# Delta rule: four 64x64 TensorE tiles by exchanged state rows, and another order of the step

## What was changed

The state's rows of odd heads hold the two batches exchanged, so that for odd heads the products on the state use the row group of the one batch and the column group of the other; consecutive heads then use all four 64x64 tiles of the array. For this, the outputs of even and odd heads go to different PSUM banks (`ky` and `mz` are pairs of banks, `gA` takes the even and `gB` the odd heads), and the host exchanges the rows of odd heads in `kqT`. This holds for the Gram products, keys on state, y from state and the change of state; `correct` and `from_chunk` keep two tiles. In the step, keys on state move in front of the first level's T and U, both Gram halves become one block, y from state moves ahead, and the logits move in front of the second level's T and U (counted from 0); VectorE's, ScalarE's and GpSimd's orders follow. `Rs` has two buffers. The core of the diff:

```diff
@@ -121,7 +121,7 @@
         norm_r, gain_r = sb("norm_r", [P, 4 * H]), sb("gain_r", [P, 4 * H])
         kq = sb("kq", [P, KQB, H, P])
         R = sb("R", [P, 2, H, 2 * D])
-        Rs, KG = sb("Rs", [P, H, D]), sb("KG", [P, 2, H, D])
+        Rs, KG = sb("Rs", [P, 2, H, D]), sb("KG", [P, 2, H, D])
         BA = sb("BA", [P, BAB, H, P])
         Br = sb("Br", [P, 2, H, P], F16)
         T = sb("T", [P, 2, H, P], F16)
@@ -141,8 +141,10 @@
         one_hot, counts_h = sb("one_hot", [P, B, E], F16), sb("counts_h", [P, E], F16)
         added = sb("added", [P, E])
         place_i, token = sb("place_i", [P, B], I32), sb("token", [P, B], I32)
-        bX, bU, gA, gB, zb, yb, kb, mb = (ctx.enter_context(nc.psum_tensor(n, [P, 512], F32)) for n in (
-            "bX", "bU", "gA", "gB", "zb", "yb", "kb", "mb"))
+        bX, bU, gA, gB = (ctx.enter_context(nc.psum_tensor(n, [P, 512], F32)) for n in ("bX", "bU", "gA", "gB"))
+        ky, mz = (ctx.enter_context(nc.psum_tensor(n, [P, 2, 512], F32)) for n in ("ky", "mz"))
+        mb, zb = mz[:, 0], mz[:, 1]
+        K_AT, Y_AT = 0, G * D
 
         in_kq = [sem(f"in_kq{b}") for b in range(KQB)]
         in_kv, in_w = ([sem(f"in_{x}{b}") for b in range(2)] for x in ("kv", "w"))
@@ -167,7 +170,7 @@
             "routed", "one_hot_ready", "rank_full", "rank_used", "place_steps", "place_ready", "counted"))
         gated, exp_done, gate_ready, gate_stored = sem("gated"), sem("exp_done"), sem("gate_ready"), sem("gate_stored")
         ids_placed, first_ids_in, cleared = sem("ids_placed"), sem("first_ids_in"), sem("cleared")
-        halves = (slice(0, G), slice(G, H))
+        halves = (slice(0, H, 2), slice(1, H, 2))
 
         def of_blocks(ap, lev, odd):
 
@@ -181,9 +184,22 @@
 
             return slice(CH * b, CH * (b + 1))
 
-        def of_state(b):
-
-            return slice(CH * b, CH * b + D)
+        def of_state(h, b):
+
+            at = CH * (b ^ h % 2)
+            return slice(at, at + D)
+
+        def of_parity(ps, at, h):
+
+            return ps[:, h % 2, at + D * (h // 2):at + D * (h // 2 + 1)]
+
+        def by_parity(ps, at):
+
+            return ps[:, :, at:at + G * D].rearrange("p a (k d) -> p k a d", d=D)
+
+        def paired(ap):
+
+            return ap.rearrange("p (k a) d -> p k a d", a=2)
 
         def in_quadrants(ap):
 
@@ -273,6 +289,7 @@
                     load_w(i, par)
                 if 1 <= i <= PAIRS - 2:
                     sp.wait_ge(r_ready, i)
+                    sp.wait_ge(kg_ready, i)
                     load_r(i + 1, n)
                 if 0 <= i <= PAIRS - 4:
                     if i >= 1:
@@ -320,9 +337,6 @@
             def body(i):
                 par, n = i % 2, (i + 1) % 2
                 inverse, post, lg, gram = stages(i)
-                if post:
-                    pool.wait_ge(z0_copied, i)
-                    pool.tensor_tensor(RmZ[:], Rs[:], Z0[:], ALU.subtract).then_inc(rmz_ready, 1)
                 if inverse:
                     heads = slice(H * (i % 4), H * (i % 4 + 1))
                     if i % 4 == 0:
@@ -338,6 +352,9 @@
                         pool.wait_ge(s_full, i - 1)
                     pool.tensor_tensor(KG[:, par], R[:, par, :, 0:D],
                                        gain_r[:, heads].unsqueeze(2).broadcast_to([P, H, D]), ALU.mult).then_inc(kg_ready, 1)
+                if post:
+                    pool.wait_ge(z0_copied, i)
+                    pool.tensor_tensor(RmZ[:], Rs[:, n], Z0[:], ALU.subtract).then_inc(rmz_ready, 1)
                 if 7 <= i < PAIRS - 1:
                     place_tokens((i - 7) // 4, ((i - 7) % 4,))
                 elif i in (PAIRS - 1, PAIRS):
@@ -441,6 +458,9 @@
                     exponents(0)
                 from_x(0)
                 from_u(0)
+                if inverse:
+                    act.wait_ge(r_ready, i + 1)
+                    copy(act, Rp[:, 0], Rs[:, par], r_high)
                 if i == 0:
                     squares(5, 1, 2)
                 elif 1 <= i <= PAIRS - 7:
@@ -455,16 +475,13 @@
                     act.wait_ge(dz_full, i)
                     copy(act, Z[:], by_heads(zb), z_ready)
                 from_u(2)
-                if inverse:
-                    act.wait_ge(r_ready, i + 1)
-                    copy(act, Rp[:, 0], Rs[:], r_high)
                 if post:
                     act.wait_ge(in_w[n], 16 * ((i - 1) // 2 + 1))
                     copy(act, w_hi[:, (i - 1) * W_PART:i * W_PART], raw_w[:, n], w_hi_done)
                     act.wait_ge(y_full, i)
                     if i >= 3:
                         act.wait_ge(x_stored[n], 32 * ((i - 1) // 2))
-                    copy(act, xs[:, n], yb[:, 0:DM], xs_ready)
+                    copy(act, xs[:, n].rearrange("p (k a d) -> p k a d", a=2, d=D), by_parity(ky, Y_AT), xs_ready)
                 from_x(3)
                 from_u(3)
                 transposed(0, gA[:])
@@ -667,7 +684,7 @@
                     if i >= 2:
                         dve.wait_ge(y_full, i - 1)
                     for k in range(G):
-                        h = G * half + k
+                        h = 2 * k + half
                         at = H * ((i + 1) % 4) + h
                         last = dve.scalar_tensor_tensor(
                             out=BA[:, (i + 1) % BAB, h], in0=(gA, gB)[half][:, P * k:P * (k + 1)],
@@ -682,28 +699,31 @@
                     norms_last(1)
                     gains(1)
                     squared_sums(4)
-                if lg:
-                    take_logits(i - 2)
-                if ranked is not None:
-                    take_ranks(ranked)
-                    place_sums(ranked)
-                    place_ids(ranked)
-                if norming:
-                    norms_first(i // 4 + 2)
-                if marking is not None:
-                    mark_best(marking)
-                    mark_ties(marking)
+                if inverse:
+                    dve.wait_ge(ks_full, i + 1)
+                    dve.wait_ge(v_scaled, i + 1)
+                    if i >= 2:
+                        dve.wait_ge(rmz_ready, i - 1)
+                    dve.tensor_tensor(paired(Rs[:, par]), paired(R[:, par, :, D:2 * D]), by_parity(ky, K_AT),
+                                      ALU.subtract).then_inc(r_ready, 1)
+                gram_drain(0)
                 level(1)
                 if post:
                     dve.wait_ge(bz_full, i)
                     dve.wait_ge(rmz_ready, i)
                     dve.tensor_tensor(Er[:], RmZ[:], by_heads(mb), ALU.subtract).then_inc(er_ready, 1)
-                gram_drain(0)
+                gram_drain(1)
                 level(2)
                 if post:
                     dve.wait_ge(e_high, i)
                     dve.tensor_tensor(Ep[:, 1], Er[:], Ep[:, 0], ALU.subtract).then_inc(e_low, 1)
-                gram_drain(1)
+                if lg:
+                    take_logits(i - 2)
+                if ranked is not None:
+                    take_ranks(ranked)
+                if inverse:
+                    dve.wait_ge(r_high, i + 1)
+                    dve.tensor_tensor(Rp[:, 1], Rs[:, par], Rp[:, 0], ALU.subtract).then_inc(r_low, 1)
                 if i == PAIRS:
                     mark_best(BATCHES - 1)
                     mark_ties(BATCHES - 1)
@@ -713,21 +733,20 @@
                     place_ids(BATCHES - 1)
                     count(BATCHES - 1)
                     gates_last(0)
-                if inverse:
-                    dve.wait_ge(ks_full, i + 1)
-                    dve.wait_ge(v_scaled, i + 1)
-                    if post:
-                        dve.wait_ge(rmz_ready, i)
-                    dve.tensor_tensor(Rs[:], R[:, par, :, D:2 * D], by_heads(kb), ALU.subtract).then_inc(r_ready, 1)
                 level(3)
-                if inverse:
-                    dve.wait_ge(r_high, i + 1)
-                    dve.tensor_tensor(Rp[:, 1], Rs[:], Rp[:, 0], ALU.subtract).then_inc(r_low, 1)
+                if ranked is not None:
+                    place_sums(ranked)
+                    place_ids(ranked)
+                if norming:
+                    norms_first(i // 4 + 2)
+                if marking is not None:
+                    mark_best(marking)
+                    mark_ties(marking)
                 level(LAST)
                 if post and i <= PAIRS - 2:
                     dve.wait_ge(s_full, i)
-                    state = St[0:PH, (i - 1) % 2]
-                    dve.tensor_tensor(state, state, by_heads(mb)[0:PH], ALU.add).then_inc(s_ready, 1)
+                    state = paired(St[0:PH, (i - 1) % 2])
+                    dve.tensor_tensor(state, state, by_parity(mz, 0)[0:PH], ALU.add).then_inc(s_ready, 1)
                 if i == 0:
                     squared_sums(5)
                 elif 1 <= i <= PAIRS - 7:
@@ -837,16 +856,16 @@
 
                     return ps[quadrant(b), D * h:D * (h + 1)]
 
-                def gram_of(half):
```

(125 more changed lines are left out.)

## The program it belongs to

```python
k_n = k / (np.linalg.norm(k, axis=-1, keepdims=True) + 1e-06)
state = np.zeros((B, H, D, D), dtype=np.float32)
for t in range(S):
    kt, vt, bt = (k_n[:, :, t], v[:, :, t], beta[:, :, t, None])
    y[:, :, t] = np.einsum('bhd,bhde->bhe', q[:, :, t], state)
    v_old = np.einsum('bhde,bhd->bhe', state, kt)
    state = state + bt[:, :, :, None] * np.einsum('bhd,bhe->bhde', kt, vt - v_old)
```

## Where the time went without the edit

| | |
|---|---|
| time, median of 3 runs (lowest to highest) | 969.22 us (966.3 to 978.14) |
| profiled execution: span | 970.9 us |
| busy: PE, PE's weight loads | 938.7 us (97%), 844.1 us (87%) |
| busy: DVE, ACT, POOL | 496.0 us (51%), 445.6 us (46%), 315.8 us (33%) |
| 200 to 300 us (delta rule), of 100 us: PE, DVE, ACT, POOL | 97.42, 74.12, 63.95, 64.95 |
| granted TensorE clock, 200 to 300 us | 1.00 |
| chain that ended last, by engine | PE 89%, DVE 5% |

### One profiled run, no edit

One profiled execution on the slowest core, in us unless ns is written; L12 is line 12 of the kernel. 1 busy time (PEld: TensorE's weight loads), 2 busy tenths in 40 slices (PEclk: granted clock), 3 DMA queues, 4 the chain that ended last, 5 costly groups with the idle time before them and its releaser, 6 DMA issues.

```text
span 970.9 us, 27629 instructions
## 1 busy us (share of the span) xinstructions
PE 938.7 (97%) x11707; PEld 844.1 (87%) x11708; DVE 496.0 (51%) x994; ACT 445.6 (46%) x803; POOL 315.8 (33%) x305
## 2 busy tenths in 40 slices
PE   7999999999999998899999899999999999999998
PEld 4788888888888884899999789899899898898897
DVE  5476777767676663364554643333333333343332
ACT  5466666666666662345555333333333333332322
POOL 5445666666666653356556300000000000000000
PEclk9699999999999999799999999999999999999999
DMA  7243343535323311246565600010100200100100
GB/s 209 63 128 105 106 125 104 179 116 158 115 85 116 96 43 19 84 169 232 201 214 209 215 24 1 9 58 1 56 11 0 65 0 0 65 0 0 65 1 32
DMA packets 39224, 84.47 MB, mean 87 GB/s; under 512 B 9656, under 2 KB 29786, under 8 KB 36816
## 3 DMA queue, kind: packets, MB, share of 16 engines
q1 hardware_dynamic: 36176, 77.89, 25.6%
q0 software_dynamic: 2944, 5.05, 1.4%
HBM read 67.16 MB, written 17.42 MB: 87 GB/s over the span
## 4 chain that ended last, share of the span: by engine, by line
PE 89%; DVE 5%; issue 2%; DMA 2%; POOL 1%; ACT 1%; DVEq 0%; POOLq 0%
PE acc L1526 21%; PE h L1510 21%; PE h L1424 7%; PE acc L1438 6%; PE bX L807 4%; PE bX L824 3%; PE bU L828 3%; PE kb L918 3%; PE mb L881 3%; PE gB L847 3%; PE gA L847 3%; PE yb L897 2%; PE yb L890 2%; DVE X L658 2%; PE mb L905 2%
## 5 line engine op out<-in xcount | busy, mean ns | idle before, releaser
L1387 DVE SCALAR_TENSOR_TENSOR sqr<-h,relu 128x512 f32<-128x512 f32 x96 | 66.4, 692 | 183.8 <-ACT relu L1274 183.8
L1274 ACT ACTIVATE relu<-h 128x512 f32<-128x512 f32 x96 | 57.6, 600 | 191.7 <-PE h L1510 191.5
L658 DVE TENSOR_TENSOR X<-bX,cst 128x512 f16<-128x512 f32 x120 | 82.7, 689 | 96.0 <-PE bX L807 90.4
L1526 PE MATMUL acc<-w_hi,hl 128*128 128x384 f32 x384 | 129.7, 338 | 0.0
L1526 PE MATMUL acc<-w_hi,hh 128*128 128x384 f32 x384 | 129.5, 337 | 0.0
L1526 PE MATMUL acc<-w_lo,hh 128*128 128x384 f32 x384 | 129.0, 336 | 0.0
L1510 PE MATMUL h<-xh,w_hi 128*128 128x512 f32 x288 | 115.1, 400 | 0.0
L1510 PE MATMUL h<-xh,w_lo 128*128 128x512 f32 x288 | 114.0, 396 | 0.0
L1510 PE MATMUL h<-xl,w_hi 128*128 128x512 f32 x288 | 113.8, 395 | 0.0
L1390 DVE TENSOR_TENSOR hl<-sqr,hh 128x512 fp32r<-128x512 f32 x96 | 66.5, 692 | 67.0 <-ACT hh L1276 67.0
L381 ACT ACTIVATE T<-bX 128x512 f16<-128x512 f32 x96 | 57.1, 595 | 82.2 <-PE bX L824 81.9
(11 more groups left out here) (165 smaller groups left out, 1991.1 us busy)
## 6 DMA issues: line engine op xcount, KB each, us to landing
raw<-wts SPq DMA_DIRECT2D x18, 1536.0 KB, 7.0
kq<-kqT SPq DMA_DIRECT2D x24, 448.0 KB, 4.1
R<-kv SPq DMA_DIRECT2D x24, 384.0 KB, 4.1
x_rows<-xs SPq DMA_DIRECT2D x48, 192.0 KB, 4.1
rows_in<-x_rows SPq DMA_DIRECT2D x8, 768.0 KB, 4.5
kn<-k_rows SPq DMA_DIRECT2D x24, 192.0 KB, 2.5
out<-rows_out SPq DMA_DIRECT2D x24, 192.0 KB, 1.9
raw_w<-first_w SPq DMA_DIRECT2D x24, 128.0 KB, 3.5
```

The source lines that it names most:

```text
L658: dve.tensor_tensor(of_blocks(X[:, lev], lev, 0), in_blocks(bX, lev), mask.unsqueeze(1).broadcast_to([P, H, *mask.shape[1:]]), ALU.mult).t ...
L1387: dve.scalar_tensor_tensor(out=sqr[:, f % 2], in0=hb[f % 2][:], scalar=0.0, in1=relu[:, f % 2], op0=ALU.max, op1=ALU.mult).then_inc(m_sqr, 1)
L1526: last = pe.matmul(acc[sub][:, 0:DM], h[:, f % 4, sub * P:(sub + 1) * P], w[1][:, f // 8].rearrange("p (f d) -> p f d", f=8)[:, f % 8], st ...
```

## On the chip

Change in run time: +3.2%.

Before 967.87 us (median of 4 runs), after 999.57 us (median of 4 runs, 995.14 to 1006.69): ratio 1.0317, 95% interval 1.0266 to 1.0367. The change makes the kernel slower.

A forecast was written before the change was run, and what follows sets the result against it. It took TensorE, almost without gaps, and a 5.3 us ring through GpSimd to bound the delta rule's steps. Savings of 1.3 us a step, mostly given back, left 0.4 us, some 10 us in all: 959 us, range 934 to 983.

The forecast's parts named there:

- The step that failed is the sum: Delta rule's 24 steps: savings less moved work and new waits, net 0.4 us a step, some 10 us in all.
- the four tiles bring the Gram products to about 1.1 us for both halves: Gram products in each delta-rule step: both halves together about 1.1 us instead of 1.09 each, saving some 1.0 us.
- the 48-column products gain 0.1 us each: Three products with 48 columns in each delta-rule step, 1.14 us for 32 passes: each gains 0.1 us.
- Its premise: The 48-column products, 35 ns apart, are already near the spacing of whole-array f16 products (16 in 0.57 us).
- Its better side: Four tiles also halve the 48-column products, 0.5 us each, about 943 us; faster by over 2% had chance 0.35.
- the saving meets waits: Of 1.3 us saved a step, waits take part: U's copy about 0.4 us, a 1.1 us Gram drain before level 1.
- GpSimd's chain: Second solve to next step's first product: GpSimd works nearly unbroken, ring 5.3 us long; TensorE saves only some 0.2 us.
- The way to the other side: Tiles not beside each other, Gram saves nothing, each step 1.3 us longer, 1000 us; slower by over 2% chance 0.16.

## Review

### Why the prediction was wrong

The prediction was 959 us (934 to 983), 10 us faster; measured were 999.57, 31.7 slower than before. The main cause of the slowdown is an order that it did not look at: in every fourth step of the delta rule VectorE now computes the experts' places behind level 3, while GpSimd's scatter, which waits for them, still stands ahead of `Br` and `TT`. GpSimd is idle 10 us, TensorE stands 4.2 us, and then it runs at 1.2 GHz for up to 17 us. With the scatter put at the end of GpSimd's step the changed kernel took 978.96 us, 13.0 us above the kernel before of the same round instead of 31.7; with only the places made late, the kernel before took 994.0 for 965.9 us.

- The step that failed is the sum: "Net: 0.4 us a step saved, some 10 us in all". It took one ordinary step and multiplied it by 24. The steps with a ranking, 20.4 to 24.1 us for 14.6 before, had no term, nor had the half clock behind them, nor TensorE's stops (the last point below). The diff showed the moved `place_ids`, and the trace of before showed the scatter (at 213.53 us) ahead of `Br` (214.84) in GpSimd's order; following the one to the other was left out.
- That the four tiles bring the Gram products to about 1.1 us for both halves was right: they take 1.0 us in the kernel after. That the 48-column products gain 0.1 us each was mis-sized: 1.14 us became 0.68, and the change of state 0.57 for 0.92. With the exchange taken out of the kernel whose scatter had been moved, 999.66 us were measured for 978.96. Its premise, that such products are already near the spacing of whole-array ones (which are bf16 in its rows, not f16) and gain little, fell. The Trainium skill, "TensorEngine Tiling (Array Packing)", section "Key Properties", says that different tiles can do weight loads and matmuls in parallel; the trace agrees. Its better side, 943 us with 0.5 us off each of the three products, does not follow from its own terms either: 0.4 us more for each in 24 steps is 29 us, which gives 930.
- That the saving meets waits was right in kind: TensorE waits 0.46 us for TT and 0.47 for the copy of U in each ordinary step, which takes 13.90 for 14.07 us where 13.7 was forecast. That ordinary step was never the loss. But GpSimd's chain is not by itself what bounds the step, as the prediction had it: with 1.27 us less of it behind the second solve the kernel took 981.33 for 978.96 us, as waits for ScalarE's copy of Z and VectorE's Ep came instead.
- The way to the other side, 1000 us because the tiles would not run beside each other, has the measured time and the wrong mechanism.
- What remains is 13.0 us, between 978.96 us with the scatter moved and 965.93 for the kernel before of the same round. Five steps of 15.5 to 18.9 us at a lower clock are enough for it: 86.5 us together, where five steps before take some 72 (an estimate). Each stands behind a stop of TensorE of 0.6 to 1.4 us within a run of products that waits for no engine. Two of the stops fall where the DMA engines are busy 0.7 to 0.9, two where their share is 0.05 and less, so contention with data transfers is not the cause of all. Filling two waits of 0.5 us in each step with products did not remove them (986.41 us). The kernel after and six variants of the two kernels have 35 such stops of 0.3 us and more from 100 to 385 us in their traces, and each ends 0.96 to 1.61 us behind the end of a packet of 16,384 bytes of the instruction queue, so TensorE waits for its own instructions. The Trainium skill, "Runtime: NRT & Kernel Launch", section "Instruction fetch mechanics", says that each engine's instructions lie in a small memory that is refilled in blocks of 256 over a DMA queue of the sequencer's; the trace agrees, with 255.5 instructions of TensorE from one packet to the next. That is read from times; no run changed it, and why some packets start late stays open.

### What to carry to other kernels

When a diff moves work that only some steps do, give those steps a sum of their own, and follow each moved result to the first instruction that waits for it in program order on every engine: an engine that waits for something nobody needs yet holds back what stands behind it. A saving on TensorE that turns into waits is worth little (1.8 us idle in a step of 13.9 here), and a wait of 4 us there costs more than its length by the clock: with only the places made late, four waits of 17.7 us together cost 28.1 us. Before filling idle time with products to hold the clock, see from the trace which stop it fell behind. Where an engine stops and waits for no other, set the stop beside the packets of the instruction queue.

### What the runs showed of the hardware that was not expected

- With four 64x64 tiles, 32 f32 passes of 48 columns take 0.61 us from start to start of the next group, 19 ns each, against 33 ns with two tiles and 25 to 26 ns from start to start of whole-array bf16 products of 48 columns.
- TensorE can stop 0.3 to 4.3 us in the middle of a run of products, waiting for no engine, with DMA shares from 0.00 to 0.94 around it; in the kernel before, with transfers of the same sizes, it did not from 100 us on. All 35 such stops end 0.96 to 1.61 us behind the end of a 16,384-byte packet of the instruction queue.
- The granted clock fell from 1.00 to 0.50 after 4.3 us with 0.18 us busy, and also after 2.0 us with 0.75 us busy.
